# Attention slots and MoE tiles written out in one list of places, with the first two slots laid out anew

## What was changed

The loop over batch entries goes: all steps of slots and MoE fills of the whole program stand in one sorted list of places, `order`. Slots 0 and 1 get an order of their own in it, `early_attention`, with places closer together. The odd T drains of these two slots go from ScalarE to VectorE, and their idle work shrinks from 12 to 8 multiplications a level. The phases of slots 1 and 2 stay on VectorE (`ON_POOL` is empty); slot 1 gets a scratch tile of its own (`tmp_early`), and the normalising and scans of slots 1 and 2 go from VectorE to GpSimd, behind their local products. k and q of slots 1 to 3 are turned by VectorE. The masks are made by ScalarE and no longer by GpSimd. In the prologue, d5 and d6 go behind the scans. The MoE fills begin in the list at place 0, and the T steps of slot 2 a little after.

```diff
-N_DVE, N_DVE_PHASE, N_TURN, N_CHAIN = (12, 11), 10, 38, 23
+N_DVE = (12, 11)
 N_LEVELS, N_MK = 7, 6
-AHEAD = ("a0", "d0", "d1", "a1", "d2", "d3", "unit", "a2", "d4", "d5")
+TOTAL = B * SLOTS
+MOE_FILLS = [list(range(0, 25)), list(range(25, FILLS))]
+ON_POOL, LAST_ROTATED_BY_DVE = (), 3
...
+def early_attention(start):
+    every = 1.42
+    steps = [(0.43 * i, ("T", i)) for i in range(TURNS)]
+    steps += [(1.4, ("L", 0)), (1.45, "M"), (1.5, "W"), (2.65, ("B", 0))]
+    steps += [x for x in score_steps(3.2, every, 0.0, every) if x[1] != ("L", 0)]
+    steps += [(14.9, ("K", 0)), (15.0, ("K", 1)), (15.1, ("K", 2)), (15.7, "U"), (16.7, ("Y", 0)), (16.8, ("Y", 1))]
+    return [(start + at, a) for at, a in steps]
+def attention():
+    steps = [(0.2, ("T", 0)), (0.6, ("T", 1)), (1.4, ("T", 2)), (2.2, ("T", 3)), (3.0, ("T", 4)), (3.8, ("T", 5))]
+    steps += [(2.6, "M"), (2.65, "W"), (5.0, ("B", 0)), *score_steps(5.5, 1.9, 3.0)]
+    return steps + [(21.2, ("K", 0)), (21.5, ("K", 1)), (21.9, ("K", 2)), (23.2, "U"), (24.9, ("Y", 0)), (25.5, ("Y", 1))]
+def phases(first):
+    steps = ((0.0, "a0"), (0.6, "d0"), (0.65, "d1"), (1.0, "a1"), (2.1, "d2"), (2.2, "d3"), (2.3, "unit"), (3.1, "a2"),
+             (3.5, "d4"), (4.3, "d5"))
+    return [(first + at, a) for at, a in steps]
+def factors(local, on_dve):
+    steps = [(local, "bp"), (local + 8.8, "pre"), (local + 9.2, "c0"), (local + 10.8, "c1"), (local + 12.4, "c2")]
+    return steps + ([(local + 12.45, "rk"), (local + 12.5, "rq")] if on_dve else [])
+def order(lag=0.0):
+    steps = []
+    def put(p, items):
+        steps.extend((at, ("att", p, a)) for at, a in items)
+    put(0, early_attention(-37.6))
+    put(0, [(-33.7, "bp"), (-32.0, "d6"), (-23.2, "pre"), (-23.0, "c0"), (-22.95, "c1"), (-22.9, "c2"),
+            (-21.4, "rk"), (-21.3, "rq")])
+    put(0, [(-37.8, "d0"), (-37.7, "d1"), (-37.6, "a1"), (-35.1, "a2"), (-35.9, "d2"), (-35.8, "d3"), (-35.7, "unit"), (-33.0, "d4"), (-32.9, "d5")])
+    put(1, [(-34.6, "a0"), (-28.9, "d0"), (-28.8, "d1"), (-28.7, "a1"), (-25.6, "d2"), (-25.5, "d3"), (-25.4, "unit"),
+            (-16.0, "a2"), (-13.7, "d4"), (-13.6, "d5")])
+    put(1, early_attention(-18.8))
+    put(1, [(-8.9, "bp"), (-7.0, "d6"), (-1.7, "pre"), (-1.6, "c0"), (-1.55, "c1"), (-1.5, "c2"),
+            (-1.4, "rk"), (-1.3, "rq")])
+    start, turned = 0.0, 4.2
+    for p in range(EARLY, TOTAL):
+        shift = max(0.0, turned - start)
+        put(p, [(start + shift + at, a) for at, a in attention()])
+        length = sum(parts(f) for f in MOE_FILLS[p % QUADS])
+        if p + 1 < TOTAL:
+            first = max(turned + 2.0, start - sum(parts(f) for f in MOE_FILLS[(p + 1) % QUADS]) + 22.0)
+            put(p, phases(first))
+            local = max(first + 10.6, start + shift + 4.6)
+            put(p, [(max(first + 5.1, start + shift + 6.2), "d6"), *factors(local, p + 1 <= LAST_ROTATED_BY_DVE)])
+            turned = local + (14.0 if p + 1 <= LAST_ROTATED_BY_DVE else 16.2)
+        start += length
     start = 0.0
+    for p in range(EARLY, TOTAL + QUADS):
+        for f in MOE_FILLS[p % QUADS]:
+            for i in range(parts(f)):
+                late = min(lag, 0.3) if F_O2 - 2 <= f < F_O2 or f == F_W - 1 else lag
+                steps.append((start + 0.5 + (late if i == parts(f) - 1 else 0), ("moe", p // QUADS - 1, (f, i))))
+                start += 1.0
     return [x for _, x in sorted(steps, key=lambda x: x[0])]
-def early_slot(p):
-    att = [(0.5 + 1.2 * i, ("T", i)) for i in range(TURNS)]
-    att += [(4.0, "M"), (4.1, "W"), (6.9, ("B", 0)), *((9.5 + 3.4 * (at - 9.5), a) for at, a in score_steps(9.5, 1.0, 1.5))]
-    att += [(37.2, ("K", 0)), (37.3, ("K", 1)), (37.4, ("K", 2)), (38.5, "U"), (39.5, ("Y", 0)),
-            (39.6, ("Y", 1))]
-    att += [(5.2, "d6"), (17.75, "bp"), (18.55, "norm")]
-    att += [(20 + 1.7 * i, ("scan", 2 ** i)) for i in range(6)]
-    att += [(36, "pre"), (37.3, "c0"), (37.31, "c1"), (37.32, "c2"), (38.6, "rk"), (38.7, "rq")]
-    att += [(37.5, "a0"), (38.7, "d0"), (38.71, "d1"), (38.8, "a1"), (39.8, "d2"), (39.81, "d3"), (39.82, "unit"),
-            (39.83, "a2"), (39.84, "d4"), (39.85, "d5")]
-    for _, a in sorted(att, key=lambda x: x[0]):
-        yield p + (a in AHEAD), a
...
+        tmp_early = h1_flat[:, 3 * J * D:7 * J * D].rearrange("x (c j d) -> x c j d", c=4, d=D)
+        chain_early = h1_flat[:, 7 * J * D:7 * J * D + 4 * D].rearrange("x (c d) -> x c d", c=4)
...
+        def unit_phase(eng, link, b, p, a):
+            un, t, own = un_of(b, p), tmp_of(b, p), second(b, p)
+            if a == "d0":
+                eng.wait_ge(squares[own], phase_value(b, p, 2, 2))
+                link(eng.tensor_tensor(t[:, 0], t[:, 0], t[:, 1], ALU.add))
+                eng.scalar_tensor_tensor(out=t[:, 1], in0=t[:, 0], scalar=TINY, in1=t[:, 0], op0=ALU.is_lt,
+                                         op1=ALU.max).then_inc(n2_ready[own], 1)
...
-                        idle_work(12 if step_n < STEPS - 1 else 6)
+                        idle_work(8 if step_n < STEPS - 1 else 4)
...
-            def slot(b, p, moe):
-                for kind, a in plan(moe):
-                    if kind == "moe":
-                        moe_fill(b, p // QUADS - 1, *a)
-                    elif has(b, p, a):
-                        step(b, p + (a in AHEAD), a)
             pe.wait_ge(eye, 1)
             step(0, -1, "bp")
             step(0, -1, "pre")
             pe.wait_ge(consts, 1)
-            for p in range(EARLY):
-                for place, a in early_slot(p):
-                    step(0, place, a)
-            pe.wait_ge(ld_w, 16 * (2 * 4 * HQ + 5))
-            with pe.Fori(0, B - 1) as b:
-                for p in range(EARLY, EARLY + SLOTS):
-                    slot(b, p, MOE_FILLS[p % QUADS])
-            for p in range(EARLY, SLOTS):
-                slot(B - 1, p, MOE_FILLS[p % QUADS])
-            for f in range(FILLS):
-                for i in range(parts(f)):
-                    moe_fill(B - 1, TILES - 1, f, i)
+            loaded = False
+            for kind, p, a in order():
+                if kind == "att":
+                    step(0, p, a)
+                    continue
+                if not loaded:
+                    pe.wait_ge(ld_w, 16 * (2 * 4 * HQ + 5))
+                    loaded = True
+                moe_fill(0, p, *a)
...
+                    if is_early(b, p) and i % 2:
+                        return
...
-            for a in ("a0", "a1", "a2", "bp", "pre"):
-                step(0, -1, a)
+            for place, a in ((-1, "a0"), (-1, "a1"), (0, "a0"), (-1, "a2")):
+                step(0, place, a)
...
+            build_masks()
+            for place, a in ((-1, "bp"), (-1, "pre")):
+                step(0, place, a)
...
+                elif a[0] == "T" and is_early(b, p) and a[1] % 2:
+                    i = a[1]
+                    if i == 1:
+                        last_y(dve, b, p)
+                    dve.wait_ge(tr_filled[tr_at(p, i)], tr_value(b, p, i))
+                    for face in range(FACES):
+                        nc.vector.tensor_copy(tokens_by_face((KT, QT)[i // 3], face, i % 3 * 4),
+                                              turned(tr[tr_at(p, i)], face))
+                        ins = nc.vector.tensor_copy(tokens_by_face(MT, face, i % 3 * 4, i // 3 * 2 * CG, CG),
+                                                    turned(tr[tr_at(p, i)], face, E2, CG))
+                    ins.then_inc(tr_drained[tr_at(p, i)], 1)
...
-            for a in ("d0", "d1", "d2", "d3", "unit", "phase", *(("chain", j) for j in range(1, J)), "d4", "d5", "d6", "norm",
-                      *(("scan", 2 ** i) for i in range(6)), "c0", "c1", "c2", "rk", "rq"):
+            for a in ("d0", "d1", "d2", "d3", "unit", "phase", *(("chain", j) for j in range(1, J)), "d4", "norm",
+                      *(("scan", 2 ** i) for i in range(6)), "d5", "c0", "c1", "c2", "rk", "d6", "rq"):
                 step(0, -1, a)
-            dve.wait_ge(consts, 1)
-            for a in ("d0", "d1", "d2", "d3", "unit", "d4", "d5"):
-                step(0, 0, a)
-            for p in range(EARLY):
-                for place, a in early_slot(p):
-                    step(0, place, a)
-            with dve.Fori(0, B - 1) as b:
-                for p in range(EARLY, EARLY + SLOTS):
-                    slot(b, p, MOE_FILLS[p % QUADS])
-            for p in range(EARLY, SLOTS):
-                slot(B - 1, p, MOE_FILLS[p % QUADS])
-            for f in range(FILLS):
-                moe_fill(B - 1, TILES - 1, f, parts(f) - 1)
+            dve.wait_ge(masks_ready, 1)
...
+            def local_products(p):
+                if p not in ON_POOL:
+                    pool.wait_ge(unit_ready, on_dve_value(0, p))
+                phase_start(nc.gpsimd, link, pool_gate, 0, p)
                 for j in range(1, J):
-                    chain(nc.gpsimd, link, planes_of(b, p + 1), j)
```

(169 more changed lines are left out.)

179 lines of the change are left out of this document (70 added, 109 removed).

## The program it belongs to

```python
def _attn_ref(q, k, v, a_re, a_im):            # B, H, S, D = 4, 8, 768, 48
    mag = np.sqrt(a_re * a_re + a_im * a_im)
    scale = np.minimum(mag, 0.999) / (mag + 1e-06)
    a_re_n, a_im_n = (a_re * scale, a_im * scale)
    S_re = S_im = zeros((B, H, D, D))
    for t in range(S):
        ar, ai = (a_re_n[:, :, t, :, None], a_im_n[:, :, t, :, None])
        new_re = ar * S_re - ai * S_im
        new_im = ar * S_im + ai * S_re
        kv = np.einsum('bhd,bhe->bhde', k[:, :, t], v[:, :, t])
        S_re, S_im = (new_re + kv, new_im)
        y[:, :, t] = np.einsum('bhd,bhde->bhe', q[:, :, t], S_re)
    return y

def _moe_ref(x, w_gate, w_val, w_out):         # 384 -> 1536 -> 384
    g = x @ w_gate
    silu = g * (1.0 / (1.0 + np.exp(-g)))
    return silu * (x @ w_val) @ w_out

def _moe2_ref(x, w1, w2, w3, w_out):           # 384 -> 768 -> 384
    h = np.maximum(np.maximum(x @ w1, x @ w2), x @ w3)
    return h @ w_out

def reference(...):
    x = _attn_ref(...).transpose(0, 2, 1, 3).reshape(B * S, H * D)   # 3072 x 384
    return _moe2_ref(_moe_ref(x, ...), ...)
```

## Where the time went without the edit

| what | us |
|---|---|
| median of 3 runs | 1390.56 (1389.56 to 1391.63) |
| the profiled execution | 1392.18, span 1390.4 |
| TensorE busy | 1254.2 (90%) |
| VectorE busy | 836.4 (60%) |
| ScalarE busy | 547.8 (39%) |
| GpSimd busy | 544.8 (39%) |
| TensorE busy from 60 to 170 us of the span | 75.34 of 110 |
| TensorE busy from 400 to 600 us of the span | 190.51 of 200 |

### Its profile

One profiled execution on the slowest core, in us unless ns is written; L12 is line 12 of the kernel. 1 busy time (PEld: TensorE's weight loads), 2 busy tenths in 40 slices (PEclk: granted clock), 3 DMA queues, 4 the chain that ended last, 5 costly groups with the idle time before them and its releaser, 6 DMA issues.

```text
span 1390.4 us, 30742 instructions
## 1 busy us (share of the span) xinstructions
PE 1254.2 (90%) x12128; PEld 793.7 (57%) x12128; DVE 836.4 (60%) x1221; ACT 547.8 (39%) x1136; POOL 544.8 (39%) x720
## 2 busy tenths in 40 slices
PE   0477689999999989999999989999999999999998
PEld 0366556665565556665565556665565556665555
DVE  7788767673958557673958547673858556341101
ACT  2534444545363344545353344534353343421100
POOL 3404082733646443733645443643645443000000
PEclk9996789999999999999999999999999999999999
DMA  3940101010010201010010201010010100000000
GB/s 84 238 139 19 42 12 41 13 36 27 2 43 3 64 8 40 14 36 26 2 43 3 59 13 40 15 36 26 2 43 3 49 13 1 10 2 18 0 0 17
DMA packets 55549, 44.59 MB, mean 32 GB/s; under 512 B 39904, under 2 KB 45280, under 8 KB 55392
## 3 DMA queue, kind: packets, MB, share of 16 engines
q1 hardware_dynamic: 51936, 37.76, 10.8%
q10 hardware_dynamic: 3456, 4.72, 0.9%
HBM read 37.75 MB, written 7.08 MB: 32 GB/s over the span
## 4 chain that ended last, share of the span: by engine, by line
PE 62%; POOL 14%; issue 10%; DVE 8%; ACT 3%; POOLq 1%; DMA 1%; DVEq 0%; SPq 0%; ACTq 0%
PE mo L493 17%; PE mo L479 16%; PE mo L486 14%; POOL chain_tmp L350 4%; POOL bp_tmp L374 3%; PE mo L500 3%; POOL un L351 3%; PE sc L571 2%; PE mo L508 2%; POOL bp L378 2%; PE sc L577 2%; POOL bp L377 2%; PE sc L600 1%; PE tr L590 1%; PE tr L537 1%
## 5 line engine op out<-in xcount | busy, mean ns | idle before, releaser
L493 PE MATMUL mo<-x2T,w_sb 128*128 128x384 f32 x864 | 298.2, 494 | 4.7 <-ACT x2T L675 4.7
L493 PEld LDWEIGHTS mo<-x2T,w_sb 128*128 128x128 f32 x864 | 157.8, 190 | 106.8 <-ACT x2T L675 7.1
L479 PE MATMUL mo<-xT,wv_sb 128*128 128x384 f32 x576 | 209.9, 501 | 0.0
L479 PE MATMUL mo<-xT,wg_sb 128*128 128x384 f32 x576 | 203.7, 490 | 0.0
L486 PE MATMUL mo<-h,wo_sb 128*128 128x384 f32 x576 | 198.5, 490 | 0.0
L479 PEld LDWEIGHTS mo<-xT,wg_sb 128*128 128x128 f32 x576 | 108.2, 192 | 69.9 <-issue 1.8
L486 PEld LDWEIGHTS mo<-h,wo_sb 128*128 128x128 f32 x576 | 105.0, 190 | 63.5 <-issue 1.4
L903 DVE TENSOR_TENSOR QT<-QT,MB 96x768 f32<-96x768 f32 x96 | 113.6, 1183 | 43.4 <-PE sc L571 25.2
L479 PEld LDWEIGHTS mo<-xT,wv_sb 128*128 128x128 f32 x576 | 103.4, 191 | 57.3 <-issue 1.2
L893 DVE TENSOR_TENSOR KT<-KT,MB 96x768 f32<-96x768 f32 x96 | 130.5, 1360 | 4.6 <-DVE h L862 4.5
L775 ACT COPY MK<-KT 96x768 f32<-96x768 f32 x80 | 73.7, 921 | 134.2 <-DVE KT L893 131.6
(11 more groups left out here) (133 smaller groups left out, 1844.4 us busy)
## 6 DMA issues: line engine op xcount, KB each, us to landing
kn<-in_k_dram SPq DMA_DIRECT2D x16, 288.0 KB, 4.5
qn<-in_q_dram SPq DMA_DIRECT2D x16, 288.0 KB, 4.5
out_dram<-x2T ACTq DMA_DIRECT2D x24, 192.0 KB, 1.9
un<-in_a_re_dram SPq DMA_DIRECT2D x15, 288.0 KB, 3.2
un<-in_a_im_dram SPq DMA_DIRECT2D x15, 288.0 KB, 3.3
w_sb<-in_moe_w_dram SPq DMA_DIRECT2D x3, 1152.0 KB, 15.9
v_turned<-in_v_dram SPq DMA_DIRECT2D x8, 288.0 KB
wo_sb<-in_moe_w_out_dram SPq DMA_DIRECT2D x1, 2304.0 KB, 21.2
```

Of the source, the lines that this page charges most:

```text
L479: last = nc.tensor.matmul(mo[bank][:, 0:TOK], w[:, c, g * P:(g + 1) * P], xT[:, c, :], start=c == 0, stop=c == KM - 1)
L493: last = nc.tensor.matmul(mo[bank][:, 0:TOK], w3_sb[i][:, c, g * P:(g + 1) * P], x2T[:, c, :], start=c == 0, stop=c == KM - 1)
```

## On the chip

Run time went up by 3.7%.

The changed kernel takes 1442.21 us (median of 4 runs, 1441.9 to 1444.27), beside 1391.1 us for the kernel before: 1.037 times as long, with an interval of 1.0352 to 1.0388. The profiled execution spans 1440.6 us.

A forecast was written before the change was run, and what follows sets the result against it. TensorE was taken to bound the MoE stretch, about 1220 us, so its begin sets the time: 27 us earlier, near 142 to 143, less some 3 us for new waits, makes 1366 us, range 1349 to 1381 (8 in 10).

The forecast's parts named there:

- MoE would begin 27 us earlier: First MoE matmul, at 170.10 us in the kernel before: claimed to begin near 142 to 143 us.
- slots 3 to 5 give back 3: Slots 3 to 5: some 3 us lost to new waits, as their phases follow closely on the turning before.
- The MoE stretch stays near 1220 us, with 3 us for new waits.: From the first MoE matmul to the end: TensorE works almost without a gap, about 1220 us, plus some 3 us.
- The strongest way to the other side: Late GpSimd delays every slot's T, 2.5 us in each of 14 slots, ending near 1400 us; chance of slower 0.05.
- Slot 0 gains little.: Slot 0: second score level starts near 72 us, after 19 us of local products; slot 1 begins near 102, not 104.7.
- 30 us from there to the T of slot 1: Second score level of slot 0 to slot 1's T: 30 us instead of 41.9, without scans and with less idle work.
- Slot 1 takes 40 us to the first MoE matmul.: Slot 1's start to the first MoE matmul: 40 us instead of 65.4, from scans, split drains and a dropped wait.
- the T with its split drains: Slot 1: T drains split over two engines, claimed to save 6 us.
- the gone wait for the T of slot 2: Before the first MoE matmul: MoE fills no longer wait for slot 2's T, claimed to save 10 us.
- The term that was too large: Slot 1: its scans leave VectorE for GpSimd, claimed to save 9 us.

## Afterwards

### Why the prediction was wrong

I predicted 1366 us, since MoE would begin 27 us earlier and slots 3 to 5 give back 3. The kernel took 1442.21 us. Of the 76 us between them, about 42 are the MoE stretch, which I had expected to grow by 3 us and which grew by 45, and about 33 are MoE's late begin (175.3 us and not 142 to 143).

The main cause of the slowdown is the place that the list gives to the phases of slots 3 to 8. In the kernel before they stood behind the scores and states of a slot, and no first score level of slots 2 to 7 waited over 0.7 us. The new list puts them, in slots 2 to 7, among the T drains and the first score levels, where ScalarE and VectorE are what TensorE waits for. With only the places of slots 2 to 15 put back, the kernel took 1415.09 us and tiles 1 and 2 took 156.1 and 154.8 instead of 176.1 and 169.3 us; with the phases at the new place in all slots it took 1527.22 us, and tiles 2 to 5 took 177 to 178 us each. Both runs moved the turning of the local products and the factors along with the phases, and in the first a load held up tile 0. So for tiles 1 and 2 the runs show that the places cost the time. That tile 0 lost its 14 us for the same reason is argued, from its waits and from the like price of tiles 2 to 5 (tile 0 took 176.1 us); how much the phases alone cost is not shown.

**The MoE stretch stays near 1220 us, with 3 us for new waits.** This step failed, and it carries the sign: the stretch grew by 45 us. I had read the places (phases two behind the last turning), but looked only for a wait of T on the turning. The wait came one step further on: the first score level waits for T drains that stand on ScalarE behind the next slot's table load and logarithms, 3.6 to 5.1 us in each of six slots. With this ScalarE step alone put later in the list the wait fell to 0.2 to 0.6 us in the three slots where the step then stood behind the last T, and stayed (5.27 us) in the one where it didn't; but other waits grew, and the kernel took 1475.02 us. In the changed kernel later levels wait as well, most of all one of slot 2 (5.6 us for VectorE, whose list holds the same phases). After such waits the granted clock falls (0.87 from 200 to 240 us of the span, where it was 1.00), and the same MoE matmuls take 13.6 us more. Of the 45 us, 30 are waiting and 15 longer work. The loss ends with tile 2 because the list moves the phases of later slots back toward their old place.

**The strongest way to the other side** said that a late GpSimd would delay the T of every slot by 2.5 us and end near 1400. The direction and the list's places were right. But GpSimd was not what TensorE waited for (3.5 us in all for its local products in the MoE stretch); the wait was at the scores, in six slots and not in 14, and the loss three times as dear per slot (45 us over six slots, 7.5 each).

**Slot 0 gains little.** The second score level started at 72.56 us, where I had said 72, after 13.3 us of waiting for the local products of slot 1 on GpSimd. The wait was foreseen, but the time was partly luck: GpSimd began these products at 55.4 us and not near 50, and took 16.5 us and not 19. But "30 us from there to the T of slot 1" was 54.1 (72.56 to 126.69). About 9 of these 24 are the squares of slot 2: they stand in ScalarE's order ahead of the copy that this level's successors need, and waited for a load that landed behind the weights at 83 us. The copy from which the scans of slot 1 start stood behind them too, so the scans ended at 105.8 us and not near 91. With only these squares later, slot 1 began 9 us earlier, and the kernel took 1434.16 us. The rest, 45 us where I had 30, stays without an experiment of its own, and its cause is open; the trace of that run shows the phases of slot 2 between the levels on VectorE, with waits of 5.8 and 3.1 us of TensorE for VectorE. I had counted what left VectorE (scans), and not what moved in.

**Slot 1 takes 40 us to the first MoE matmul.** It took 48.6 us (126.69 to 175.31), 16.8 less than before: the one part of the change that gained, by two thirds of what I had put down. By the trace the T with its split drains gave 4.0 us (from the first T to the first score level, 13.3 before, 9.3 after) where I had 6, and the gone wait for the T of slot 2 gave 9.4 where I had 10. The term that was too large is the scans: from the first score level to the end of the output, slot 1 became 3.3 us shorter where I had 9.

So MoE began at 175.3 and not at 142 to 143 us; that ate the gain, and the places of the phases turned it into a loss. With the places of slots 2 to 15 put back and the squares later, the kernel took 1401.81 us, 1.0068 times the kernel before: no gain on balance, with a load that still held up tile 0 by 12 us.

### What to carry to other kernels

When engines work through fixed lists, moving work in a list isn't free where the engine's total load is small: ask, for each place, who waits behind it on the same engine, and whether the operation there can itself be blocked (by a load, another engine). Read the waits of the bottleneck engine by the step they stand at, tile by tile; a loss that ends after some tiles points to the schedule, not to the work. Price a few microseconds of waiting of TensorE with the clock that falls after it: here 30 us of waiting came with 15 us of slower work.

### What the runs showed of the hardware

VectorE's operations with two inputs in SBUF are often slower while GpSimd is at work. In the changed kernel the same multiplication took 0.93 us at 88.71, in the midst of GpSimd's scans, and 0.39 at 145.94, where GpSimd stood idle:

```profile
88.71 0.93 DVE L1127 TENSOR_TENSOR MB<-MB 96x192 f32<-96x192 f32 x1
...
145.94 0.39 DVE L1127 TENSOR_TENSOR MB<-MB 96x192 f32<-96x192 f32 x1
```

Not every overlap costs: in the kernel before, the same multiplication took 0.39 us at 67.76, beside GpSimd's local products. The 96x768 multiplications of QT, where they stand alone in the timeline of the changed kernel, took 0.95 to 0.96 us with GpSimd idle (32 of them), and 0.95 to 2.44, median 1.08, beside its work (61). VectorE's MoE drains, which have one input in PSUM, took 0.55 us (median) either way.

GpSimd suffers as well (its spans are rough): one addition took 0.38 us while VectorE stood idle, and its like, beside VectorE's multiplications of 96x768 and 128x576, 3.19:

```profile
112.26 0.38 POOL L385 TENSOR_TENSOR un<-chain_tmp 128x96 f32<-128x96 f32 x1
...
113.39 3.19 POOL L385 TENSOR_TENSOR un<-chain_tmp 128x96 f32<-128x96 f32 x1
```

The Trainium skill, "GPSIMD Engine Reference", section "Specifications", says that GpSimd shares its interfaces to SBUF with VectorE, with contention where VectorE's instructions have two inputs in SBUF; these rows agree, as VectorE's multiplications here have two such inputs. How much of the early slots' time this is was not measured: no run took the one engine away from the other.
